# Inverting the softmax sums after their transpose instead of before it

### What is the reference?

```python
scores = scores - np.max(scores, axis=-1, keepdims=True)
attn = np.exp(scores)
attn = attn / (np.sum(attn, axis=-1, keepdims=True) + 1e-09)
return np.matmul(attn, v)          # (4, 8, 576, 64)
...
x = attn_out.transpose(0, 2, 1, 3).reshape(B * S, H * D)
h = x @ w_in                       # then softmax gate, layer norm, @ w_out
```

### What was edited?

The sums are transposed as they are and inverted on VectorE in `rinvT`, the whole tile each time (two times 128 elements a partition). The first inversion stands in the slot of head 28, the second after the first tile of token group 1. SyncE stores the inverses once VectorE is done, and the load of `xb` for group 3 is issued behind the second store.

```diff
@@ sync: after the last head loads
-            sp.wait_ge(rinvT_ready, 2)
+            sp.wait_ge(rinv_done, 1)
             store_rinv(slice(0, LAST))
...
             store_x(HEADS - 1, 1)
-            load_xb(3)
-            sp.wait_ge(rinvT_ready, 4)
+            sp.wait_ge(rinv_done, 2)
             store_rinv(slice(LAST, HEADS))
             sp.wait_ge(rinv_stored, 16 * 2 * NCH)
             for g in range(3, NG):
-                if g > 3:
-                    load_xb(g)
+                load_xb(g)
                 sp.wait_ge(xg_ready, g - 1)
                 load_rinv(g)
@@ tensor: slot
                 if known == RTURN:
                     pe.wait_ge(exp_done, NCH * t)
-                    pe.wait_ge(rinv_done, 1)
                     turn_sums(2)
@@ tensor: behind the last slot
             slot(HEADS + 1, 1, HEADS + 1)
-            pe.wait_ge(rinv_done, 2)
+            pe.wait_ge(pt_lo_done, 4 * HEADS)
             turn_sums(4)
@@ vector
-            def invert_sums(n, heads):
+            def invert_sums(n):
 
-                own = sums_all[:, :, heads]
-                dve.wait_ge(exp_done, NCH * heads.stop)
-                dve.tensor_scalar(own, own, EPS_SUM, None, ALU.add).then_inc(rinv_step, 1)
+                flat = rinvT[:, :, :].rearrange("p a b -> p (a b)")
+                dve.wait_ge(rinvT_ready, 2 * n)
+                dve.tensor_scalar(flat, flat, EPS_SUM, None, ALU.add).then_inc(rinv_step, 1)
                 dve.wait_ge(rinv_step, n)
-                dve.reciprocal(own, own).then_inc(rinv_done, 1)
+                dve.reciprocal(flat, flat).then_inc(rinv_done, 1)
@@ vector: slot
                 if live(known, 0):
                     row_max(t, par, 2)
+                if known == RTURN:
+                    invert_sums(1)
                 if live(known, 1):
                     pt_low(2, t, par, known)
@@ vector: the slots
-            invert_sums(1, slice(0, LAST))
             for t in range(HEADS - 4, HEADS):
                 slot(t, t % 2, t)
             x_low(0, 0, 0)
             slot(HEADS, 0, HEADS)
-            invert_sums(2, slice(LAST, HEADS))
@@ vector: group
-            def group(g, base, first, more=True):
+            def group(g, base, first, more=True, last_sums=False):
                 for i in range(3):
                     ab = (base + i) % 2
                     tile(g, i, ab, first)
...
                         wout_low(range(5, FB))
+                    if last_sums and i == 0:
+                        invert_sums(2)
...
             group(0, 0, True)
-            group(1, 1, False)
+            group(1, 1, False, last_sums=True)
```

More of the change, by code:

```diff
@@ L270, in attention_and_mlp @@
         RTURN = HEADS - 4
-        LAST = HEADS - HB
         AHEAD = 2
@@ L397, in load_rinv @@
                         sp.dma_start(dst, src.broadcast_to([D, KC, GT // 2])).then_inc(rinvB_loaded[g % 2], 16)
+            LAST = HEADS - HB
             reload(HEADS - 4, 0)
```

### What does the profiler show before the change?

One profiled execution on the slowest core, in us unless ns is written; L12 is line 12 of the kernel. 1 busy time (PEld: TensorE's weight loads), 2 busy tenths in 40 slices (PEclk: granted clock), 3 DMA queues, 4 the chain that ended last, 5 costly groups with the idle time before them and its releaser, 6 DMA issues.

```text
span 734.3 us, 12544 instructions
## 1 busy us (share of the span) xinstructions
PE 707.2 (96%) x4248; PEld 657.8 (90%) x4248; DVE 391.2 (53%) x700; ACT 320.4 (44%) x765; POOL 253.0 (34%) x284
## 2 busy tenths in 40 slices
PE   3899999998999999999999999999999999999998
PEld 3789998887887898989898999989999899899996
DVE  7999999999868556363535446303113132032120
ACT  3899998898865334242414415112112121121211
POOL 8767778988888464343102000000000000000000
PEclk9999999999999999999999999999999999999999
DMA  6577776778576140900000031010000000100101
GB/s 184 167 205 223 192 200 187 195 191 226 128 173 137 44 87 19 240 1 1 1 1 1 0 115 58 1 44 1 12 31 1 29 14 1 43 0 0 43 0 43
DMA packets 57718, 59.47 MB, mean 81 GB/s; under 512 B 23060, under 2 KB 44692, under 8 KB 57652
## 3 DMA queue, kind: packets, MB, share of 16 engines
q1 hardware_dynamic: 57684, 59.02, 29.9%
HBM read 44.15 MB, written 10.10 MB: 74 GB/s over the span
## 4 chain that ended last, share of the span: by engine, by line
PE 73%; DVE 7%; issue 5%; POOL 5%; ACT 4%; DMA 2%; SPq 2%; DVEq 0%; POOLq 0%; ACTq 0%
PE ps L675 10%; PE ps L676 10%; PE ps L677 10%; PE ps L593 5%; PE ps L595 5%; PE ps L594 5%; PE ps L519 4%; PE ps L521 3%; PE ps L520 3%; PE ps L692 3%; PE ps L691 3%; PE ps L690 3%; DVE nmax L1087 3%; DVE q_a L1080 3%; ACT probs L875 2%
## 5 line engine op out<-in xcount | busy, mean ns | idle before, releaser
L677 PE MATMUL ps<-x_lo,w_hi 128*128 (+1 forms) x432 | 144.4, 334 | 0.0
L675 PE MATMUL ps<-x_hi,w_hi 128*128 128x384 f32 x432 | 144.3, 334 | 0.0
L676 PE MATMUL ps<-x_hi,w_lo 128*128 128x384 f32 x432 | 144.3, 334 | 0.0
L875 ACT ACTIVATE probs<-ps,nmax 128x576 f32<-128x576 f32 (+4 forms) x160 | 82.7, 535 | 6.6 <-DVE nmax L1087 6.5
L485 PE MATMUL ps<-ident,probs 128*128 128x128 f32 x480 | 75.7, 282 | 8.6 <-DVE pt_lo L1094 5.5
L1094 DVE TENSOR_TENSOR pt_lo<-ps,pt_hi 128x512 fp32r<-128x512 f32 (+1 forms) x128 | 78.3, 652 | 7.6 <-ACT pt_hi L885 4.5
L675 PEld LDWEIGHTS ps<-x_hi,w_hi 128*128 128x128 f32 x432 | 81.1, 188 | 0.2
L676 PEld LDWEIGHTS ps<-x_hi,w_lo 128*128 128x128 f32 x432 | 81.1, 188 | 0.2
L677 PEld LDWEIGHTS ps<-x_lo,w_hi 128*128 128x128 f32 x432 | 81.1, 188 | 0.0
L467 PE MATMUL ps<-k_a,q_a 128*128 128x288 f32 (+2 forms) x192 | 62.7, 335 | 12.9 <-POOL qk_b L748 10.8
L885 ACT ACTIVATE pt_hi<-ps 128x512 fp32r<-128x512 f32 (+1 forms) x128 | 69.7, 573 | 11.3 <-PE ps L485 9.2
(11 more groups left out here) (100 smaller groups left out, 1454.5 us busy)
## 6 DMA issues: line engine op xcount, KB each, us to landing
qk_raw<-in_qk_dram SPq DMA_DIRECT2D x32, 576.0 KB, 4.4
xT<-halves SPq DMA_DIRECT2D x32, 144.0 KB, 2.4
xb_dram<-halves SPq DMA_DIRECT2D x32, 144.0 KB, 2.4
xb<-xb_dram SPq DMA_DIRECT2D x24, 192.0 KB, 3.6
rinvB<-rsum_dram SPq DMA_DIRECT2D x24, 192.0 KB, 4.5
stage<-in_moe_w_dram SPq DMA_DIRECT2D x18, 256.0 KB, 4.6
out_dram<-stage SPq DMA_DIRECT2D x18, 256.0 KB, 2.0
v_raw<-in_v_dram SPq DMA_DIRECT2D x32, 128.0 KB, 3.7
```

The lines of the kernel that those rows point to most:

```text
L675: pe.matmul(dst, w_hi[f][:, i, c, :], x2_hi[par][:, c, :], start=(c == 0), stop=False)
L676: pe.matmul(dst, w_lo[f][:, i, c, :], x2_hi[par][:, c, :], start=False, stop=False)
L677: mm = pe.matmul(dst, w_hi[f][:, i, c, :], x2_lo[:, c, bass.ds(g * GT, GT)], start=False, stop=(c == KC - 1))
L875: act.activation(dst, SCORES[c], ACT.Exp, bias=nmax[par][:, c:c + 1], accum_out=sums_all[:, c, bass.ds(t, 1)]).then_inc(exp_done, 1)
```

### How long did it take before?

| what | value |
|---|---|
| median of 3 runs | 736.17 us (734.86 to 739.52) |
| the profiled execution: its time, its span | 736.17 us, 734.3 us |
| TensorE busy | 707.2 us (96%) |
| VectorE busy | 391.2 us (53%) |
| ScalarE busy | 320.4 us (44%) |
| GpSimd busy | 253.0 us (34%) |
| TensorE's share of the chain of waits | 73% |
| load of `xb`, median from issue to landing | 3.6 us |
| normalization of tile 2 of group 1 on GpSimd | 0.55 us (power, from 268.08), then 1.20 us (scale, from 268.84) |

### What was expected?

The prediction took TensorE to bound the kernel from about 240 us on, with nothing taken off its path. It summed 736.2 + 1.5 (attention) + 5.6 (group 1) = 743.3 us, between 740.3 and 745.8.

### Did it help?

Slower: a run takes 0.96% more time than it did.

| | kernel before | changed kernel |
|---|---|---|
| median | 735.8 us (4 runs, 734.86 to 739.52) | 743.55 us (4 runs, 743.26 to 746.23) |
| ratio, 95% interval | 1 | 1.0096 (1.0073 to 1.0118), or 7.1 us (5.4 to 8.7) |
| profiled execution: time, span | 736.17 us, 734.3 us | 741.23 us, 739.4 us |
| TensorE's mean granted clock there | 1.000 | 0.998 |

The ratio is the one on record; the two medians alone would give 1.0105. The profiled execution of the changed kernel is its fastest on record (741.23 to 746.3 us), so the traces show 5.1 us of the difference and not 7.1.

A forecast was written before the change was run, and what follows sets the result against it.

The forecast's parts named there:

- Both places: Attention at 189.52 us, before head 27's transposed pieces, 1.5 us; token group 1 after the variance ending at 255.03 us, 5.6 us.
- The main cause: Group 1: the load of `xb`, issued behind five stores, makes GpSimd's join end at 272.0 us instead of following 257.04.
- Its size, 5.6 us forecast: Group 1: TensorE's transposes begin 5.6 us late, with no idle time later to win it back.
- transposes ... begin near 276: Group 1: after the join and two normalizations, TensorE's transposes begin near 276 us; before, they began at 270.32.
- The first inversion, 1.5 us forecast: Attention, before head 27's pieces at 189.52 us: 1.5 of the new inversion's 2.2 us on VectorE stay.
- nothing is won when it goes: Attention: the old inversion of 24 heads stood while TensorE waited for head 28's auxiliary rows, so removing it gains nothing.
- The second inversion's own time: Group 1, after the variance ending at 255.03 us: reciprocal about 1.75 us, with the addition 2.2, ending near 257.3.
- The way to the other side: Strongest case for not slower: short reciprocal, loads landing in 3.6 us, attention absorbing VectorE's insertion; 739.7 us, within 1%.
- the second stall: Group 1, TensorE's delay from the late load: 5.6 us in the main forecast, 3.5 us in the not-slower case.

### Why was the prediction right?

Forecast were 743.3 us, between 740.3 and 745.8; measured were 743.55. Both places were named rightly, but two sizes were off in opposite directions and cancelled. That the two figures agree to 0.3 us is luck: single executions of the changed kernel lie between 741.23 and 746.3 us. The ratio, 1.0096 (1.0073 to 1.0118), lies at the edge between "within 1%" and "slower by over 1%", which were given 0.53 and 0.45.

**The main cause.** The forecast was that the load of `xb` for group 3, moved behind the second inversion and its store, would hold GpSimd's join, and with it the normalizations and TensorE. That is what happened, and it is nearly all of the outcome. With that load alone put back ahead of the store the changed kernel took 736.86 us, 0.4 us (-0.5 to 1.4) above the kernel before; with the second store of the inverses and that load behind it made late in the kernel before, and not one instruction added to VectorE, it took 741.73 us, 5.2 us (3.3 to 7.1) above. The late store is not the cause, since it was as late in the kernel of 736.86 us. The two costs taken singly make 5.6 us, and the whole change measured 7.1 (5.4 to 8.7); the intervals allow this, and no run tells whether there is more to it. That it works through GpSimd's program order was shown by moving the join behind the normalizations, with the load left late: 736.87 us, 1.0 us (-0.1 to 2.3) above the kernel before.

**Its size, 5.6 us forecast.** It was right in sum and wrong in its parts. The step "transposes ... begin near 276" was 1.3 us too late: they began at 274.01 us in a trace that ran 0.71 us ahead, so at 274.7 on the same scale. The last of the five stores landed 1.23 us after its own issue began, where 2 us had been added to the end of all issues, and the five took 1.65 us to issue, not 1.85; so the load went out 1.5 us sooner than forecast (258.94 + 0.71 against 261.2). The four loads then took 3.68 us to issue, not 2.66, which gave part of it back. What the sum lacked was TensorE's clock. After the 4.28 us of idle time the granted clock stood at 0.50 while TensorE worked its next 2.9 us, which cost 1.4 us; in two other kernels with the same stall it stood there for 4.8 and 4.7 us of work, which cost about 2.3. The page of the kernel before gives a clock of full speed throughout, and the forecast counted no cost of the clock; but TensorE never waited longer than 1.64 us there after its first matmul. Ahead of that first matmul it stood idle for 10.83 us, and the rows of the kernel before show what followed:

```profile
11.21 0.44 PE L468 MATMUL ps<-qk_b 128*128 128x288 f32 x1
...
14.94 0.29 PE L468 MATMUL ps<-qk_b 128*128 128x288 f32 x1
```

Matmuls with 288 columns started 0.24 us apart at 11.2 us and 0.13 us apart at 15 us. The windows view prints a clock of 1.00 for both, so that the low clock is inferred from these durations and not shown. The Trainium skill has the rule, on its page "TensorE: Matmul & The Clock Gate", section "Why this matters for your kernels": idle gaps between bursts of matmuls, if they are long enough, drop the clock to half. The traces agree: 4.28 us of idle time went with a fall to 0.50, 1.64 us in the kernel before left it at 1.00. The prediction would have come closer in its parts with it.

**The first inversion, 1.5 us forecast.** The mis-sized term. The part behind the new inversion was nearly right in size: from the transposes of the sums to the first layer the stretch grew from 26.5 to 27.8 us, 1.3 us of the 2.4 that the inversion took. Its reason was misread: the forecast had the chain of waits run through VectorE from 189.52 us on, and in the kernel before it ran through GpSimd until 196.93 us, which may be why not all of the 2.4 us stayed. The step that failed is "nothing is won when it goes", said of the old inversion. In the one trace at hand TensorE waited 1.64 us for the auxiliary rows of head 28, and the inversion ended in the shadow of this wait and of the scores behind it. In the two other traces of kernels that keep the old inversion those rows came sooner (waits for them of 0.48 and 0.41 us), and TensorE waited 0.43 and 0.50 us for the old inversion itself. Counted over the whole end of attention, those two traces take 30.68 us and the three with the new inversion 31.01 to 31.61: a net loss of 0.3 to 0.9 us, not 1.5. This rests on single traces; the timings agree (0.4 us with the load put back) but can't resolve it.

**The second inversion's own time.** The reciprocal was forecast at 1.75 us from the slope of 40 and 120 elements, and took 1.75 for 256. The addition before it was put at 0.45 us without a row; a straight line through its two rows (415 ns for 40 elements, 703 for 120) would give 1.2 us, and it took 0.64 in attention and 0.28 here. On TensorE's path it left 0.29 us, since VectorE had 1.40 us of idle time before the third tile's maximum.

**The way to the other side.** The case for "not slower" had the second stall at 3.5 us and the first absorbed, which makes 739.7 us. Of the first, 0.3 to 0.9 us net stayed; the second, 4.4 us and 1.4 of the clock on top, was not shorter.

### What carries over to other kernels?

When a load moves later, look not at who needs its data but at what stands behind the waiting instruction in the same in-order queue: in the changed kernel the joined data were ready at 270.12 us, and ScalarE, the first to use them after GpSimd's own division, read them at 291.86, while the normalizations behind the join were wanted at once. On a kernel bound by TensorE, price a new stall at its length plus what runs at the lower clock behind it, here a third to a half more. And a wait that hides another in one trace need not do so in the next execution: the wait for the auxiliary rows was 1.64 us in one trace of the kernel before and 0.4 to 0.5 us in two kernels with the same work there.

### What did the runs show of the hardware?

- One idle stretch of 4.2 to 4.3 us of TensorE, in three kernels, was followed by work at a granted clock of 0.50 for 2.9, 4.8 and 4.7 us. Executions of the changed kernel with a lower mean clock are mostly the slower ones: of the 27 on record, those at 0.998 have a median of 741.9 us (7 runs), at 0.997 of 742.7 (10 runs), at 0.995 of 744.2 (6 runs), at 0.993 of 746.2 (3 runs), and the one at 0.992 took 745.0. So part of the scatter goes with the clock. That it is the clock behind this one stall is likely but not shown, since only means are on record. The kernel before shows mean clocks of 0.994 to 0.998 in 4 of 20 runs too, with times of 737.4 to 738.5 us; what stalls it there was not looked into.
- VectorE's addition of a constant on 128x256 f32 took 0.64 us in attention and 0.28 us in group 1, the same operation on the same tile; the reciprocal took 1.75 us in both places. GpSimd was busy throughout from 187 to 189 us, and idle until 254.40 us in the other case. The Trainium skill, page "GPSIMD Engine Reference", section "Specifications", says that GpSimd shares its SBUF interfaces with VectorE and that they contend where VectorE's operation is in a mode with two ports or reads two inputs from SBUF. The trace is in keeping with that; it was not tested by itself, and no row tells the mode of this operation.
